# Linear attention and two feed-forward layers on one core: the first units with alternate output banks, loads issued by ACT, and four weight splits on DVE

**Trace summary.** How to read it: one execution, slowest core, us unless ns; L and a number is a source line. 1 busy time by engine, 2 the same in 40 slices (tenths; PEclk the granted TensorE clock), 3 DMA queues, 4 the chain that set the end, 5 groups by cost and what they waited for, 6 DMA issues and landing times.

```text
span 713.0 us, 14539 instructions
## 1 busy us (share of the span) xinstructions
PE 698.1 (98%) x5713; PEld 597.4 (84%) x5713; DVE 338.3 (47%) x797; ACT 174.1 (24%) x306; POOL 201.2 (28%) x256
## 2 busy tenths in 40 slices
PE   8699999999999999999999999999999999999998
PEld 5599999999998888888888888888878888788886
DVE  6876776767522233242314142433464455645454
ACT  1221111111133111231112321213342324422232
POOL 8797555554435000250000430003500003400000
PEclk9889999999999999999999999999999999999999
DMA  8846643444254000140000330001400002001011
GB/s 234 224 128 192 190 112 100 113 127 119 62 178 134 0 0 0 44 132 0 0 0 0 88 88 0 0 0 31 146 1 0 0 0 66 23 1 44 0 44 44
DMA packets 26398, 47.53 MB, mean 67 GB/s; under 512 B 4160, under 2 KB 15728, under 8 KB 26224
## 3 DMA queue, kind: packets, MB, share of 16 engines
q1 hardware_dynamic: 26352, 46.89, 22.3%
HBM read 43.31 MB, written 2.38 MB: 64 GB/s over the span
## 4 chain that ended last, share of the span: by engine, by line
PE 78%; DMA 6%; POOL 6%; DVE 4%; SPq 3%; issue 3%; ACT 1%; POOLq 0%; DVEq 0%
PE psW L801 9%; PE psW L803 8%; PE psW L802 8%; PE psH L801 7%; PE psH L803 7%; PE psH L802 7%; DMA arena<-in_rows 6%; PE psA L803 6%; PE psA L802 6%; PE psA L801 6%; PE psY L803 4%; PE psY L802 4%; PE psY L801 4%; PE psY L858 2%; PE psA L834 1%
## 5 line engine op out<-in xcount | busy, mean ns | idle before, releaser
L407 POOL TENSOR_TENSOR w_lo<-raw,w_hi 128x768 fp32r<-128x768 f32 x48 | 90.2, 1893 | 351.8 <-ACT w_hi L699 351.8
L801 PE MATMUL psW<-h_hi,w_hi 128*128 128x512 f32 (+1 forms) x384 | 138.2, 360 | 1.9 <-DVE h_lo L668 1.9
L803 PE MATMUL psW<-h_hi,w_lo 128*128 128x512 f32 (+1 forms) x384 | 134.1, 349 | 0.0
L802 PE MATMUL psW<-h_lo,w_hi 128*128 128x512 f32 (+1 forms) x384 | 134.0, 349 | 0.0
L801 PE MATMUL psH<-x,w_hi 128*128 (+1 forms) x324 | 112.1, 346 | 0.0
L802 PE MATMUL psH<-x,w_hi 128*128 (+1 forms) x324 | 111.5, 344 | 0.0
L803 PE MATMUL psH<-x,w_lo 128*128 (+1 forms) x324 | 111.4, 344 | 0.0
L801 PEld LDWEIGHTS psW<-h_hi,w_hi 128*128 128x128 f32 x384 | 72.3, 188 | 15.1 <-issue 2.7
L802 PEld LDWEIGHTS psW<-h_lo,w_hi 128*128 128x128 f32 x384 | 72.4, 189 | 9.3
L803 PEld LDWEIGHTS psW<-h_hi,w_lo 128*128 128x128 f32 x384 | 72.4, 188 | 9.3
L628 DVE SCALAR_TENSOR_TENSOR h_lo<-psA,h_hi 128x512 fp32r<-128x512 f32 x36 | 24.9, 692 | 102.1 <-ACT h_hi L721 102.1
(11 more groups left out here) (110 smaller groups left out, 1039.9 us busy)
## 6 DMA issues: line engine op xcount, KB each, us to landing
raw<-in_w_units SPq DMA_DIRECT2D x48, 384.0 KB, 3.1
arena<-in_rows SPq DMA_DIRECT2D x20, 288.0 KB, 2.9
arena<-in_v_l SPq DMA_DIRECT2D x20, 240.0 KB, 3.3
arena<-p_scratch SPq DMA_DIRECT2D x1, 2304.0 KB, 8.4
out<-acc SPq DMA_DIRECT2D x9, 256.0 KB, 2.1
arena<-in_k_t SPq DMA_DIRECT2D x20, 112.0 KB, 2.0
arena<-in_r_t SPq DMA_DIRECT2D x20, 112.0 KB, 2.6
arena<-in_rows SPq DMA_DIRECT2D x40, 48.0 KB, 2.9
```

The lines of the kernel that those rows point to most:

```text
L407: nc.gpsimd.tensor_tensor(w_lo[:, f, :], raw[:, f % RAW, :], w_hi[:, f, :].bitcast(F32), ALU.subtract).then_inc(w_done, 1)
L801: pe.matmul(o, a_hi, b_hi, start=start, stop=False, skip_group_check=True)
L802: pe.matmul(o, a_hi, b_lo, start=False, stop=False, skip_group_check=True)
L803: return pe.matmul(o, a_lo, b_hi, start=False, stop=stop, skip_group_check=True)
```

**Timings so far.**

- median of 3 runs: 711.1 us (710.87 to 712.61)
- profiled execution, own time: 714.81 us
- its span: 713.0 us
- PE busy in the span: 698.1 us (98%)
- DVE, POOL, ACT busy: 338.3, 201.2, 174.1 us
- mean granted clock: 0.99

**Task.**

```python
# attention, per batch and head; state starts at zero
for t in range(S):                                   # S = 768, D = 48, B = 2, H = 8
    cur = einsum('bhd,bhe->bhde', u * k[t], v[t])
    y[t] = einsum('bhd,bhde->bhe', r[t], state + cur)
    state = w * state + einsum('bhd,bhe->bhde', k[t], v[t])
x = y as (1536 tokens, 384)
# mixture, 4 experts, hidden 1024
x = sum_e p[:, e] * (relu(x @ w1[e]) @ w2[e])        # p = domain_probs / their sum
# feed-forward, hidden 2048
out = elu(x @ w_in) @ w_out
```

**Patch.** Outputs of units 1 and 3 go to a second bank; the scores of the next unit come before a unit's outputs on PE for the first four units, with four buffers for masked scores; ACT makes the two smallest levels of keys and queries for units 1 to 4; ACT issues the loads of `ident`, `un` and the first rows; DVE splits weight units 0 to 3, POOL splits 4 to 7 ahead of the products of units 6 and 7; POOL makes `ks` ahead of the products; the gates are made in front; two warm-up matmuls go.

```diff
+SMALL = 2
-WHI_AT = [2, 3, 3, 4, 4, 5, 5, 6]
-WLO_UNIT = [3, 4, 4, 5, 5, 6, 6, 7]
+WHI_AT = [2, 3, 4, 4, 5, 5, 6, 6]
+WLO_UNIT = [3, 3, 4, 4, 5, 5, 6, 6]
-        am = sb("am", [P, 2, LW])
+        am = sb("am", [P, 4, LW])
-            split = 0 < u < GP or u % GP == GP - 1
+            split = 1 < u < GP or u % GP == GP - 1
+        def y_bank(u):
+            return psW2[1] if u < LAG and u % 2 else psY
+        def by_act(u):
+            return 1 <= u <= LAG
...
 # SP
             sp.dma_start(wc[:, :], w_t).then_inc(w_in, 16)
+            sp.dma_start(dpn[:, :, :], dp).then_inc(dp_in, 16)
             load_rk(0)
-            (un, load_nat(0), ident: now issued by ACT)
...
-            load_weights(0)
             load_rk(3)
             load_nat(3)
+            load_weights(0)
...
 # POOL
+                lo = int(part(v, 0) == 0)      # r0 leaves out the part that no state precedes
...
             for v in range(1, NU):
+                wait(pool, nat_in[home(v)], 48 * loads(v))
+                keys_for_states(v)
+                for f in range(RAW, U8):
+                    if WLO_UNIT[f] == v - 1:
+                        split(0, f)
                 products(v)
-                keys_for_states(v)
                 queries_for_states(v)
                 values(v)
-                for f in range(U8):
-                    if WLO_UNIT[f] == v:
-                        split(0, f)
...
 # DVE: keys(v) and queries(v)
-                for l in range(NL):
+                for l in range(SMALL if by_act(v) else 0, NL):
...
 # DVE
             keys(0)
             queries(0)
+            gates()
             dots(0)
             keys(1)
-            for u in range(KS):
+            queries(1)
+            mask(0)
+            mask(1)
+            for u in range(LAG):
+                states(u)
+                mask(2 * u + 2)
+                mask(2 * u + 3)
+                if u:
+                    evacuate(u - 1)
+                if u < LAG - 1:
+                    dots(u + 1)
+                    keys(u + 2)
+                    queries(u + 2)
+                else:
+                    split(0)
+                    dots(LAG)
+            for u in range(LAG, KS):
...
+                if u == LAG:
+                    split(1)
+                    keys(u + 1)
...
+                if u == LAG:
+                    dots(u + 1)
+                    split(2)
+                    split(3)
...
 # ACT
+            def small_levels(v):
+                b, g = v % 2, v % GP
+                act.wait_ge(rk_in[home(v)], 32 * loads(v))
+                if v >= 2:
+                    act.wait_ge(a_mm, 2 * v - 2)
+                for l in range(SMALL):
+                    n = LV[l]
+                    for e in range(n // 2):
+                        nc.scalar.activation(lvl(kc[:, b, l, :], n // 2)[:, :, e], first(kT[home(v)], n)[:, :, e],
+                                             ACT.Copy, scale=power(g, n // 2 - 1 - e))
+                        ins = nc.scalar.activation(lvl(rs[:, b, l, :], n // 2)[:, :, e],
+                                                   second(rT[home(v)], n)[:, :, e], ACT.Copy, scale=power(g, e))
+                ins.then_inc(small_done, 1)
...
+            small_levels(1)
             for u in range(KS):
                 if 1 <= u <= NU:
                     evacuate(u - 1)
+                if by_act(u + 2):
+                    small_levels(u + 2)
...
 # PE
-            warm_up(2)
             scores(0)
             scores(1)
+            pe.wait_ge(gate_step, 4)
+            pe.transpose(gate, ...)
...
+                    if u < LAG:
+                        scores(2 * u + 2)
+                        scores(2 * u + 3)
                     local(2 * u)
                     local(2 * u + 1)
                     output(2 * u)
                     output(2 * u + 1)
-                    if u + 1 < NU:
+                    if LAG <= u < NU - 1:
                         scores(2 * u + 2)
                         scores(2 * u + 3)
```

More of the change, by code:

```diff
@@ L203, in build @@
         rs_done = sem("rs_done")
+        small_done = sem("small_done")
         r0_done = sem("r0_done")
@@ L254, in powers, with power @@
             return psP[0:DP, :].rearrange("p (g n) -> p g n", g=GP)[:, g:g + 1, k * HS:(k + 1) * HS]
+        def power(g, n):
+            return pw[:, g:g + 1, n:n + 1].rearrange("p g n -> p (g n)")
         def heads_of(u):
-            split = 0 < u < GP or u % GP == GP - 1
+            split = 1 < u < GP or u % GP == GP - 1
             return [slice(0, D), slice(HP, DP)] if split else [slice(0, DP)]
@@ L264, in x_unit, with y_unit @@
             return x3[rows, k, :] if qq == 0 else x[rows, k, qq - 1, t * TW:(t + 1) * TW]
-        def y_unit(rows):
-            return psY[rows, 0:TW]
+        def y_bank(u):
+            return psW2[1] if u < LAG and u % 2 else psY
+        def y_unit(u, rows):
+            return y_bank(u)[rows, 0:TW]
+        def by_act(u):
+            return 1 <= u <= LAG
         def added(u, i):
             c, odd = divmod(i, 2)
-            bank, at = (psY, TW) if not odd else (psW2[0], 0) if u <= LAG else (psA[0], LW)
+            bank, at = (y_bank(u), TW) if not odd else (psW2[0], 0) if u <= LAG else (psA[0], LW)
             return bank[:, at + c * D:at + (c + 1) * D]
@@ L304, in load_rk @@
                     sp.wait_ge(r0_done, old + 1)
+                    if by_act(old):
+                        sp.wait_ge(small_done, old)
                 sp.dma_start(kT[b], k_t[v]).then_inc(rk_in[b], 16)
@@ L326, in move_tail @@
                 part = HP - D
-                sp.wait_ge(xlo_done, GP * t + (GP - 1 if t else 1))
+                sp.wait_ge(xlo_done, GP * t + (GP - 1 if t else 2))
                 for hd in range(2):
@@ L346, in _ @@
             load_vl(1)
-            sp.dma_start(dpn[:, :, :], dp).then_inc(dp_in, 16)
-            load_weights(0)
             load_rk(3)
             load_nat(3)
+            load_weights(0)
             load_vl(2)
@@ L406, in split @@
                 wait(pool, whi_done, U8 * G + f + 1)
+                if isinstance(G, int) and f == RAW:
+                    wait(pool, w_done, RAW)
                 nc.gpsimd.tensor_tensor(w_lo[:, f, :], raw[:, f % RAW, :], w_hi[:, f, :].bitcast(F32),
@@ L436, in queries_for_states @@
                     wait(pool, o_mm, 2 * v - 2)
-                nc.gpsimd.tensor_tensor(lvl(r0[:, b, :], SC), lvl(rT[home(v)], SC),
-                                        pw[:, g:g + 1, 0:SC].broadcast_to([DP, PARTS, SC]),
+                lo = int(part(v, 0) == 0)
+                nc.gpsimd.tensor_tensor(lvl(r0[:, b, :], SC)[:, lo:], lvl(rT[home(v)], SC)[:, lo:],
+                                        pw[:, g:g + 1, 0:SC].broadcast_to([DP, PARTS - lo, SC]),
                                         ALU.mult).then_inc(r0_done, 1)
@@ L519, in mask @@
                 dve.wait_ge(a_mm, a + 1)
-                if a >= 2:
-                    dve.wait_ge(o_mm, a - 1)
+                if a >= 4:
+                    dve.wait_ge(o_mm, a - 3)
                 if a == 0:
                     dve.wait_ge(lmask_got, 16)
-                nc.vector.tensor_tensor(am[:, a % 2, :], psA[a % 2][:, 0:LW], lmask[:, :], ALU.mult).then_inc(
+                nc.vector.tensor_tensor(am[:, a % 4, :], psA[a % 2][:, 0:LW], lmask[:, :], ALU.mult).then_inc(
                     am_done, 1)
@@ L547, in evacuate @@
                 for rows in heads_of(u):
-                    ins = nc.vector.tensor_tensor(x_unit(1, u, rows), y_unit(rows), x_unit(0, u, rows).bitcast(F32),
+                    ins = nc.vector.tensor_tensor(x_unit(1, u, rows), y_unit(u, rows), x_unit(0, u, rows).bitcast(F32),
                                                   ALU.subtract)
@@ L568, in low_step, with split @@
                     in1=h_hi[:, j % RING, 0:TW].bitcast(F32), op0=ALU.max, op1=ALU.subtract).then_inc(hlo_done, 1)
+            def split(f):
+                dve.wait_ge(whi_done, f + 1)
+                nc.vector.tensor_tensor(w_lo[:, f, :], raw[:, f, :], w_hi[:, f, :].bitcast(F32),
+                                        ALU.subtract).then_inc(w_done, 1)
             def sums(t):
@@ L580, in sums @@
                 nc.vector.tensor_tensor(to[:, 2, :], psW2[1][:, 0:TW], p, ALU.mult).then_inc(w0_free, 1)
-            nc.vector.memset(am[:, :, :], 0.0).then_inc(warm, 1)
+            nc.vector.memset(am[:, 0:2, :], 0.0).then_inc(warm, 1)
             nc.vector.memset(vq[:, :, :, :, :], 0.0).then_inc(padded, 1)
@@ L595, in _ @@
             queries(0)
+            gates()
             dots(0)
             keys(1)
-            for u in range(KS):
-                if 1 <= u <= NU:
-                    evacuate(u - 1)
-                if u < NU:
+            queries(1)
[6 more added lines that the diff above has]
+                if u:
+                    evacuate(u - 1)
+                if u < LAG - 1:
[6 more added lines that the diff above has]
```

(55 more changed lines are left out.)

**Predicted.** DVE bounds the kernel up to unit 4, PE from there. Some 4 us from an earlier expert's step and perhaps 2 to 3 from the clock, limited by POOL, were kept as 4 to 5: 706.6 us, range 701.5 to 711.5.

**Effect.** New time over old: 1.0101, so slower.

The median after the change is 720.8 us (720.25 to 721.54, 6 runs), beside 712.9 us for the kernel before in the same runs (710.87 to 714.45); the ratio is 1.0101, with a 95% interval of 1.0079 to 1.0123. The forecast started from 711.1 us, the median of three executions; twenty later ones of the same kernel gave 713.2 us. The profiled execution took 720.58 us; its span grew from 713.0 to 718.8 us. The profiled execution of the kernel before, with 714.81 us, was one of its slower ones, so the two profiles are 5.8 us apart where the medians are 7.9, and no profile here shows the other 2 us.

What follows compares the result with a forecast made beforehand.

Steps and rivals of the forecast that it cites:

- 4 to 5 us of gain: Whole kernel: what the prediction kept in all after POOL's limit, since four splits now stand before the products of units 6 and 7.
- The way to the other side: Units 6 and 7: splits wait for late high parts, products and loads slip 6 us, PE starves, 714 us; slower 0.13.
- the lighter DVE: Up to unit 4: 4.5, 1.4 and 0.4 us off DVE's way, about 2 us added; expert's step some 4 us earlier.
- the forecast size: First units: the first expert's step can start some 4 us earlier.
- a denser PE: Where the clock was 0.60, 36 to 42 us: fuller PE might keep it up and give 2 to 3 us more.
- the dip: PE's clock of 0.60 between 36 and 42 us, just where PE was full; it may only move.
- PE's pace of 8.1 us for a unit: From unit 4 on, PE never pauses and takes 8.1 us a unit, so early savings are kept if POOL keeps ahead.
- POOL limits what the first units can pass on: POOL's chain of load and products takes 8 to 9 us a unit; it ran only about 8 us ahead at the end.

**Why the prediction was wrong.**

**The main cause.** POOL made the low parts of weight units 6 and 7 ahead of the products of unit 7, where POOL had made its splits behind a unit's values before. With these two splits put behind the values of units 6 and 7, and nothing else, the kernel took 715.93 instead of 720.79 us; with all four of POOL's splits put behind, 714.97 us, against 713.2 to 713.3 us for the kernel before beside them. So their place makes most of the loss, 4.9 to 5.8 us. The path is one of fixed orders: the products wait behind the splits, the dots of unit 7 (DVE's row sums of the products) wait for them (2.93 us), the evacuation and the mask stand behind the dots, and PE stood still for 2.96 us before the state update of unit 7. PE's clock was below full (0.93) in that stretch. The local step of unit 7, the first matmuls of its output, came 5.7 us late, and PE, which takes about 8.1 us for a later unit in either kernel, never made it good.

**The step that failed.** The prediction said that taking four splits off POOL does not shorten its chain in full, since the other four now stand before the products of units 6 and 7. It named their new place and gave it no price, and still kept 4 to 5 us of gain. For the pair ahead of unit 7 the price was 4.9 us (720.79 to 715.93). In the changed kernel POOL stood idle for 3.52 us until the rows of unit 7 landed, and made the two splits only then, ahead of the products. With all four splits behind the values, a pair of splits ran from 52.81 to 56.45 us, in the time of that wait, and the products of unit 7 were made by 58.7 us instead of 64.6. With weight unit 7 loaded earlier and the order kept, PE still stood for 2.21 us and the kernel took 719.24 us, so the order costs more than the late load.

**The way to the other side.** The prediction named it: the splits wait for late high parts, the products of units 6 and 7 slip by 6 us, PE starves. This is what happened: the products of unit 7 began at 62.9 us instead of 55.4, 7.5 us later. Two things were off. It was given too small a chance, and 714 us as its price; and the hold-up reached PE through the dots on DVE within the same unit, and not only through the loads behind it.

**DVE in the first units.** The prediction said that the lighter DVE lets the first expert's step start some 4 us earlier. This step failed too, and at a time before the splits have any part: the first matmul of the expert came at 36.46 us instead of 37.15, 0.7 us earlier. PE stood idle for 5.9 us between the local steps of unit 0 and unit 4 in the kernel before, in the kernel after, and with both POOL's splits and the loads put back. The busy time in these three stretches, in that order, shows it (the stretch and its length; PE, weight loads, DVE, ACT, POOL; then the granted clock, DMA share and GB/s):

```profile
12.95:41.01 28.06, 22.14 (x459) 20.60 (x460) 22.60 (x86) 5.51 (x12) 24.32 (x39) 0.76 0.79 219
```

```profile
16.45:40.77 24.32, 18.42 (x421) 16.62 (x420) 18.69 (x64) 12.71 (x39) 18.67 (x33) 0.85 0.75 205
```

```profile
14.92:39.39 24.47, 18.54 (x420) 16.61 (x419) 18.57 (x64) 13.39 (x42) 18.25 (x33) 0.85 0.72 214
```

Before, all of it was waiting for DVE's states and evacuations. In the kernel after, 3.05 us are pauses that the profile labels "issue", and 2.71 us are two waits for DVE that the kernel before does not have, in PE's timeline:

```profile
36.13 0.21 PE L886 MATMUL psY<-acc,ks 64*48 64x48 f32 x1 [1.83 <-DVE x L564]
38.67 0.58 PE L869 MATMUL psH<-x,w_hi 128*128 128x256 f32 x1 [0.88 <-DVE w_lo L588]
```

The first is the evacuation of unit 3, by ACT and then by DVE. In the kernel before, PE made the scores of unit 4 in that time; the change moved them ahead of unit 3's outputs, and PE had nothing left to do until the evacuation was over. All seven kernels with the change show the same 1.83 us. The second is a weight split, now on DVE. The prediction counted work off DVE and had no term for either wait. The stretch itself did get 3.7 us shorter, but not by less waiting: the scores of unit 1 had moved out of it, and its mean clock was 0.85 instead of 0.76. No run took these waits away, so what each is worth in time is not shown. With the loads alone put back the expert's first matmul came at 32.67 us in the one profile, 4.5 us earlier than before the change, and with the splits put back too at 35.19, so the forecast size was met once and did not come again.

**The loads.** Unit 0 itself was 3.5 us late, and the prediction had no term for the loads. Their move to ACT and their new order put the first keys at 8.75 us instead of 4.69, since the rows that they wait for landed later; with the loads back on SP the first keys were at 4.67 us and unit 4 at 36.97 us, 4.0 us earlier than before the change. That gain was gone by unit 7 (66.01 us against 65.31), and the time was 719.01 us. With POOL's splits behind the values already, putting the loads back took the time from 714.97 to 713.33 us, but the intervals of the two overlap (1.0007 to 1.0040, 0.9984 to 1.0026).

**Even with both undone there was no gain.** With the splits behind and the loads on SP the kernel took 713.33 us, the same as before (ratio 1.0005, 0.9984 to 1.0026). In its profile unit 4 came at 39.39 us, 2.4 us later than in the run with the loads alone put back, though the two programs are the same up to there: the clock between 12 and 18 us was 0.50 instead of 0.72, and a pause inside a row of matmuls was 2.0 us instead of 0.4. Putting back two warm-up matmuls raised that clock to 1.00, but the time to 712.76 us is no difference that can be told (0.9965 to 1.0005). The rest of the gain went where PE stood idle, as told above; how it divides between the clock, the pauses and the wait for unit 3 is open, since no run has separated them.

**The clock.** The prediction hoped for 2 to 3 us from a denser PE, or that the dip may only move. It moved: 0.50 between 12 and 18 us, and 0.66 between 36 and 42. From unit 4 to unit 5 PE took 9.96 us after the change and 8.10 before. The mean granted clock of the six executions after was 0.985 to 0.988, that of twenty of the kernel before 0.990 to 0.997; how much of the loss is the clock's own, no run shows. The dip of before did not stand only where PE was full, as the prediction had it: the clock was 0.55 between 30 and 36 us too, with PE busy 4.84 of 6 us.

**What held.** PE's pace of 8.1 us for a unit, and that POOL limits what the first units can pass on.

**What to carry to other kernels.**

On an engine that other engines wait for, ask of each moved operation what stands behind it, and who waits for that; taking half of the work off it can still cost time, if the other half moves from a gap to the front of the chain. Where orders are fixed, follow a delay through each engine's next operations: here a weight split on POOL stopped a mask on DVE and so a matmul on PE. When an engine is made lighter, follow what the other engine will wait for next: here PE's idle time in the first units stayed at 5.9 us, with other waits in it. And look at when the first operands land before moving loads to a second queue: here they landed after 6.7 us instead of 3.7.

**What the runs showed of the hardware.**

**POOL and DVE slow each other.** The kernel after, timelines of POOL and then of DVE, while DVE makes two splits, each from two inputs in SBUF:

```profile
42.45 2.27 POOL L460 TENSOR_TENSOR vv<-acc,q 128x192 f32<-128x192 f32 x2 [2.23 <-DVE q L530]
```

```profile
42.22 2.13 DVE L588 TENSOR_TENSOR w_lo<-raw,w_hi 128x768 fp32r<-128x768 f32 x2
```

The same two operations took POOL 0.97 us elsewhere in this kernel, and the longest of DVE's splits took 1.26 us against a median of 0.955. At 37.66 us another operation of POOL took 1.42 us instead of 0.59, while DVE's split ran from 37.67 to 38.62 us. So moving splits to DVE cost POOL some 2 us of its own in unit 5 (1.30 and 0.83 us), which the prediction had not in its sum; no run took this away by itself. The Trainium skill says in "SBUF — State Buffer", section "Who interferes with whom", that a DVE instruction with two SBUF inputs contends with a GpSimd instruction that reads SBUF, over a pair of ports that it calls an exclusive lock; the 2.27 against 0.97 us agree.

**Loads moved to a second queue, and a later first operand.** The DMA view of the first 35 us, of the kernel before and then of the kernel after (KB each, median us to landing):

```profile
arena<-in_r_t SPq DMA_DIRECT2D x3, 112.0 KB, 3.7
```

```profile
arena<-in_r_t SPq DMA_DIRECT2D x3, 112.0 KB, 6.7
```

With the loads back on SP it was 3.3 us. The Trainium skill states in "DMA: Bandwidth & Descriptors", section "Queues, rings and completion order", that SP and ACT each own one row of rings on the same 16 engines, and that each engine takes turns between its rows; the longer landing agrees with that, though the order of the loads on SP changed as well.

**Pauses inside a row of matmuls.** In the outputs of unit 2 PE stood still for 2.27 us in the middle of a row of twenty matmuls, between which the program has no wait; the profile labels it "issue":

```profile
28.97 0.43 PE L930 MATMUL psY<-am,lead_vl 64*48 64x64 f32 x8 [2.27 <-issue]
```

The same row showed pauses of 2.36, 2.70, 2.64, 0.44, 2.00 and 2.02 us in the six other kernels after it, and the kernel before shows no such pause on PE in its first 80 us. The DMA records of all seven have a 16 KB packet of a queue marked "instruction" just ahead of it, and PE goes on 1.3 to 1.5 us after that packet has landed (in the kernel after it ran from 26.29 to 27.58 us, and PE went on at 28.97); the DMA engines were busy throughout (share 1.04 between 24 and 30 us). With two warm-up matmuls more ahead, the pause came behind the 8th matmul of the row instead of the 12th. Both fit a wait for PE's own instructions, but no run tested the cause, and in the kernel before such a packet landed at 25.49 us without a pause behind it.
